# Finishing the second expert layer's output matmuls by token halves, with a signal for each half

### What does this kernel compute?

```python
def reference(x, weight, ...):               # x: (4, 3584, 192) f32
    w = softmax(weight)                      # 8 heads, 7 taps
    x = filter(x, w).reshape(14336, 192)
    # first expert layer, for tokens with x @ w_skip > 0 (others pass unchanged)
    #   out = x + gate * (relu(x @ w1[e]) @ w2[e])
    # second expert layer, for all tokens
    #   e   = argmax(x @ w_gate);  gate = softmax(x @ w_gate)[e]
    #   eom = sigmoid(x @ w_output_gate)
    #   out = gate * eom[e] * (relu(x @ w1[e]) @ w2[e])
    # w1: (8, 192, 1024), w2: (8, 1024, 192), all f32
```

### What does the change do?

In the second expert layer (m = 1) the output matmuls run over all chunks for token half 0, then over all chunks for half 1. Half 0 has a signal of its own, `y0_ready`, and so has its finished row block, `row0_ready`; the old signals now stand for half 1. ScalarE, VectorE and GpSimd wait for each half in turn, and VectorE's copy of the token numbers is moved ahead of the two sums, in both layers. The first expert layer keeps its order of matmuls.

```diff
--- before.py
+++ after.py
@@ -178,7 +178,7 @@
         w_high, w_low1, w_low2 = map(sem, ("w_high", "w_low1", "w_low2"))
 
         names = ("prep_in", "keep_in", "x_trans", "xT_ready", "x_high", "h_ready", "h_high", "h_low",
-                 "y_ready", "yrows_ready", "yT_ready", "yT_copied", "scores", "z",
+                 "y0_ready", "y_ready", "row0_ready", "yrows_ready", "yT_ready", "yT_copied", "scores", "z",
                  "e", "hot", "rank", "slots", "y_part", "copied", "sent", "step")
         mix_sems = [{n: sem(f"m{m}_{n}") for n in names} for m in range(2)]
 
@@ -472,9 +472,9 @@
 
                 def send(r, between=lambda: None):
 
-                    pool.wait_ge(s["yrows_ready"], r + (1 + m))
-                    settle(pool)
                     if m == 0:
+                        pool.wait_ge(s["yrows_ready"], r + 1)
+                        settle(pool)
                         pool.wait_ge(s["sent"], r * 32 + 16)
                         settle(pool)
                         nc.gpsimd.tensor_copy(s_rows[:], y_rows[:]).then_inc(s["copied"], 1)
@@ -488,6 +488,8 @@
                                 in_=s_rows[:, h, :], in_offset=None,
                                 bounds_check=ROWS - 1, oob_is_err=False).then_inc(s["sent"], 16)
                         else:
+                            pool.wait_ge(s["row0_ready"] if h == 0 else s["yrows_ready"], r + (1 if h == 0 else 2))
+                            settle(pool)
                             nc.gpsimd.indirect_dma_start(
                                 out=out, out_offset=bass.IndirectOffsetOnAxis(ap=out_i[:, h:h + 1], axis=0),
                                 in_=y_rows[:, h, 0:D], in_offset=None,
@@ -639,8 +641,8 @@
                 def y_half(g, s=s):
 
                     act.wait_ge(s["keep_in"], g * 16 + 16)
-                    act.wait_ge(s["y_ready"], g + 2)
                     for h in range(SUB):
+                        act.wait_ge(s["y0_ready"] if h == 0 else s["y_ready"], g + (1 if h == 0 else 2))
                         nc.scalar.mul(y_part[:, h, :], bank[Y[h]][:, 0:D],
                                       xkeep[:, h, GATE:GATE + 1]).then_inc(s["y_part"], 1)
 
@@ -977,8 +979,8 @@
 
                 def result(g, s=s, m=m):
                     dve.wait_ge(s["keep_in"], g * 16 + 16)
-                    dve.wait_ge(s["y_ready"], g + 2)
                     if m == 0:
+                        dve.wait_ge(s["y_ready"], g + 2)
                         dve.wait_ge(s["copied"], g + 1)
                         dve.wait_ge(s["yT_ready"], g + 1)
                     else:
@@ -989,13 +991,13 @@
                             nc.vector.scalar_tensor_tensor(y_part[:, h, :], bank[Y[h]][:, 0:D], gated,
                                                            xkeep[:, h, 0:D], ALU.mult, ALU.add
                                                            ).then_inc(s["y_part"], 1)
+                    nc.vector.tensor_copy(y_rows[:, :, TOK] if m == 0 else out_i[:], xkeep[:, :, TOK])
                     for h in range(SUB):
                         gated = xkeep[:, h, GATE:GATE + 1]
                         dve.wait_ge(s["y_part"], g * SUB + (h + 1))
                         nc.vector.scalar_tensor_tensor(y_rows[:, h, 0:D], bank[Y[h]][:, D:2 * D], gated,
-                                                       y_part[:, h, :], ALU.mult, ALU.add)
-                    nc.vector.tensor_copy(y_rows[:, :, TOK] if m == 0 else out_i[:],
-                                          xkeep[:, :, TOK]).then_inc(s["yrows_ready"], 1)
+                                                       y_part[:, h, :], ALU.mult, ALU.add
+                                                       ).then_inc(s[("row0_ready", "yrows_ready")[h]], 1)
 
                 if m == 0:
 
@@ -1244,7 +1246,28 @@
                         if c == 1:
                             between()
 
+                def output_by_halves(par, s, g, between):
+                    for h in range(SUB):
+                        t = slice(h * 128, (h + 1) * 128)
+                        for j in range(FC):
+                            if h == 0 and j % 2 == 0:
+                                pe.wait_ge(s["h_low"], g * PAIRS + (j // 2 + 1))
+                            both = w2[:, par, j, :, :].rearrange("p a d -> p (a d)")
+                            if j == 0:
+                                nc.tensor.matmul(bank[Y[h]][:, 0:2 * D], hh[:, j, t], both, start=True, stop=False)
+                            last = nc.tensor.matmul(bank[Y[h]][:, 0:D], hl[:, j, t], w2[:, par, j, 0, :],
+                                                    start=False, stop=False)
+                            if j > 0:
+                                last = nc.tensor.matmul(bank[Y[h]][:, 0:2 * D], hh[:, j, t], both,
+                                                        start=False, stop=(j == FC - 1))
+                            if h == 1 and j == 3:
+                                between()
+                        last.then_inc(s[("y0_ready", "y_ready")[h]], 1)
+
                 def second_layer(par, s, g, between):
+                    if s is mix_sems[1]:
+                        output_by_halves(par, s, g, between)
+                        return
                     for j in range(FC):
                         if j % 2 == 0:
                             pe.wait_ge(s["h_low"], g * PAIRS + (j // 2 + 1))
```

### Where does the old version spend its time?

The page is one execution under the profiler, slowest core; times in us unless marked ns, Lnnn a source line. Parts: engine busy times, 40 slices in busy tenths (PEclk is TensorE's granted clock), DMA queues, the critical chain, the costliest instruction groups (busy, mean ns, idle before and its releaser), DMA issues.

```text
span 1093.9 us, 31682 instructions
## 1 busy us (share of the span) xinstructions
PE 1042.1 (95%) x8511; PEld 981.7 (90%) x8512; DVE 698.5 (64%) x2234; ACT 524.9 (48%) x1180; POOL 386.6 (35%) x432
## 2 busy tenths in 40 slices
PE   7887779799999999999999999999999999999996
PEld 7665668699999999999999999999999999999996
DVE  1555677488778788878755555555656555565554
ACT  2445543244444545454455554545555455454443
POOL 3677774133332333233323232322323232232222
PEclk9999999899999999999999999999999999999998
DMA  8965245343334434344244443434444343333331
GB/s 229 280 183 159 80 105 164 91 106 80 87 84 86 111 77 104 77 102 104 49 120 93 105 94 90 114 65 105 98 102 99 65 119 82 68 65 65 60 64 45
DMA packets 249870, 111.45 MB, mean 102 GB/s; under 512 B 168715, under 2 KB 244094, under 8 KB 249848
## 3 DMA queue, kind: packets, MB, share of 16 engines
q1 hardware_dynamic: 207344, 60.88, 26.9%
q0 software_dynamic: 15424, 30.97, 8.0%
q10 hardware_dynamic: 27080, 19.36, 6.7%
HBM read 78.57 MB, written 34.28 MB: 103 GB/s over the span
## 4 chain that ended last, share of the span: by engine, by line
PE 85%; DVE 3%; issue 3%; DMA 2%; POOL 2%; SPq 2%; ACT 2%; POOLq 0%; ACTq 0%; DVEq 0%
PE bank L1241 33%; PE bank L1255 26%; PE bank L1262 12%; PE bank L1232 6%; POOL buckets L466 2%; PE bank L1210 2%; PE bank L1093 1%; ACT rows L572 1%; PE bank L1209 1%; DMA buckets<-rows,slot_i 1%; PE bank L1169 1%; SPq L241 1%; PE bank L1170 1%; PE bank L1198 1%; PE bank L1199 1%
## 5 line engine op out<-in xcount | busy, mean ns | idle before, releaser
L1255 PE MATMUL bank<-w,hh 128*128 128x384 f32 x1488 | 444.3, 361 | 0.0
L1262 PE MATMUL bank<-w,hl 128*128 128x192 f32 x1488 | 363.8, 255 | 0.0
L920 DVE SCALAR_TENSOR_TENSOR hl<-bank,hh 128x512 fp32r<-128x512 f32 x372 | 252.4, 688 | 119.7 <-ACT hh L636 118.9
L636 ACT ACTIVATE hh<-bank 128x512 fp32r<-128x512 f32 x372 | 221.5, 598 | 158.3 <-PE bank L1241 151.7
L1262 PEld LDWEIGHTS bank<-w,hl 128*128 128x128 f32 x1488 | 282.8, 191 | 0.0
L1255 PEld LDWEIGHTS bank<-w,hh 128*128 128x128 f32 x1488 | 280.2, 188 | 0.9
L491 POOL DMA_INDIRECT out<-y_rows,out_i x120 | 117.5, 979 | 386.4 <-DVE out_i L997 351.9
L1241 PE MATMUL bank<-xAh,w1h 128*128 128x256 f32 x744 | 220.9, 297 | 0.0
L1241 PE MATMUL bank<-xAh,w1l 128*128 128x256 f32 x744 | 208.4, 280 | 0.0
L1241 PE MATMUL bank<-xB,w1h 128*128 128x256 f32 x744 | 207.8, 279 | 0.0
L1241 PE MATMUL bank<-xAl,w1h 128*128 128x256 f32 x744 | 207.3, 279 | 0.0
(11 more groups left out here) (161 smaller groups left out, 1378.7 us busy)
## 6 DMA issues: line engine op xcount, KB each, us to landing
xkeep<-buckets ACTq DMA_DIRECT2D x93, 196.0 KB, 2.7
xblocks<-buckets SPq DMA_DIRECT2D x564, 32.0 KB
xwin<-x SPq DMA_DIRECT2D x16, 672.0 KB
raw<-w_all SPq DMA_DIRECT2D x56, 192.0 KB
raw<-w_all SPq DMA_DIRECT2D x56, 128.0 KB
raw<-w_all SPq DMA_DIRECT2D x112, 64.0 KB
buckets<-filler POOLq DMA_DIRECT2D x15, 196.0 KB, 3.2
out<-y_rows,out_i POOLq DMA_INDIRECT x120
```

The costliest lines, as they stand in the source:

```text
L636: nc.scalar.activation(hh[:, 2 * c:2 * c + 2, :].rearrange("p c t -> p (c t)"), bank[c][:], ACT.Relu).then_inc(s["h_high"], 1)
L920: nc.vector.scalar_tensor_tensor(hl[:, 2 * c:2 * c + 2, :].rearrange("p c t -> p (c t)"), bank[c][:], 0.0, h, ALU.max, ALU.subtract).then_ ...
L1255: return nc.tensor.matmul(bank[Y[h]][:, 0:2 * D], hh[:, j, t], w2[:, par, j, :, :].rearrange("p a d -> p (a d)"), start=(j == 0), stop=(j ...
L1262: last = nc.tensor.matmul(bank[Y[h]][:, 0:D], hl[:, j, t], w2[:, par, j, 0, :], start=False, stop=False)
```

### What were the times without the change?

| What | Value |
|---|---|
| Time, median of 3 (lowest, highest) | 1094.19 us (1093.89, 1096.08) |
| Time of the profiled execution | 1095.51 us |
| Its span in the profile | 1093.9 us |
| TensorE matmul busy | 1042.1 us (95%) |
| TensorE weight loads busy | 981.7 us (90%) |
| VectorE busy | 698.5 us (64%) |
| ScalarE busy | 524.9 us (48%) |
| GpSimd busy | 386.6 us (35%) |
| TensorE's share of the chain that ended last | 85% |
| Granted TensorE clock, mean | 0.989 of full |

### What was expected?

The prediction took TensorE to bound the second expert layer. From 1094.2 us it took off 1.3 us for the tail and added 3 us of stalls, giving 1095.9 us, range 1092.6 to 1100.5.

### What happened to the run time?

New time over old: 0.9983, so close to no change.

| | before | after |
|---|---|---|
| Time, median of 22 runs each (lowest, highest) | 1093.89 us (1091.98, 1096.08) | 1092.05 us (1089.65, 1095.20) |
| Ratio after to before, 95% interval | | 0.9983 (0.9976 to 0.9990) |
| Span of the profiled execution | 1093.9 us | 1092.6 us |
| Time of the profiled execution | 1095.51 us | 1094.20 us |
| TensorE matmul busy | 1042.1 us | 1044.6 us |

The account below looks back on a forecast made before the run.

Parts of the forecast that it names:

- gain in the tail: Behind the last matmul: only half 1's chain follows, so its scatter starts near 1087.4 instead of 1088.73, 1.3 us less, once.
- loss by stalls in the 60 output tiles: Second layer: TensorE waits 0.03 to 0.1 us per output tile for the last hl pair, 2 to 6 us, likeliest 3.
- TensorE bounds the stage: Second expert layer: matmuls run back to back, 9.19 us a tile, and the chain of waits runs along TensorE.
- any shortening of the chain behind a tile is hidden except at the end: ScalarE, VectorE and scatter chain: hidden behind TensorE in all other tiles, where its shortening is worth nothing.
- the margin of the last hl pair: Second layer: pair needed in group 7 instead of 13, so its margin falls from about 1.74 us to 0.02 us.
- TensorE's queue would need time to restart the load: Weight load after VectorE's last hl step: a queue restart, with no size of its own, was a condition of the stall.
- The way to the other side: The weight load still finds hl in time, nothing stalls, and the tail's gain alone is left: 1092.9 us or less.

Follow-up runs that it names:

- the same edit in the old order: Kernel before, with VectorE's two transposes of the next tile's x put ahead of the last hl pair in the second layer's loop: 1095.76 us, one execution.
- The two delayed kernels: Changed kernel, with a 128x160 VectorE write or the next x's two transposes ahead of the last hl pair: 1096.50 us and 1107.82 us, one execution each.
- the tiny write: Changed kernel with one small VectorE write ahead of the last hl pair in each of the second layer's 58 loop tiles: 1090.89 us, one execution.

### Why was the prediction wrong?

The forecast was 1095.9 us (1092.6 to 1100.5): 1.3 us of gain in the tail, 3 us of loss by stalls in the 60 output tiles. The time is 1092.05 us beside 1093.89 us, faster by 1.84 us and just under the range.

The main cause of the outcome is the tail behind the last matmul, worth 1.33 us. With half 0 finished and signalled early, its row block is ready 0.40 us behind the last matmul's start, and the last scatter starts 2.55 us behind that start instead of 3.88 us. With the order of matmuls alone and no early signal that distance stays 3.88 us and the time is 1094.14 us beside 1093.77 us; with the signals alone in the old order it is 3.19 us. Another 0.2 us comes from a tile period of 9.1833 us instead of 9.1867 us (the order alone has it too, the signals alone do not), which makes 1.5 us, inside the measured interval of 1.1 to 2.6 us. The remaining 0.3 us can't be told from scatter. The index copy was moved in the first expert layer as well, and no run has that alone.

Point by point:

- That TensorE bounds the stage, and that any shortening of the chain behind a tile is hidden except at the end: right. The period moved by 0.0033 us of 9.19.
- That the margin of the last hl pair nearly vanishes: right. A tile has 16 groups of output matmuls, one for each chunk and half; the last two chunks of `hl`, VectorE's rest part, are needed from group 7 in the new order and from group 13 in the old. In the changed kernel the first load of that pair starts 0.03 us late. With the pair delayed by 0.11 us the kernel loses 0.08 us a tile, with 0.32 us it loses 0.29 us in one tile read and 0.30 us on average (1107.82 us in one execution), while the same edit in the old order loses nothing (period 9.1867 us).
- That a late load would stall TensorE by 0.03 to 0.1 us a tile, 3 us in all: wrong, and this is the step that failed. The load did come 0.03 us late, and the stall was none. I held the load's usual start (0.18 us ahead of its matmul) to be the latest one that does no harm. It is not: the load that began 0.14 us ahead still served its matmul on time. The trace of before could have told that, in the first layer of the same tile, where matmuls follow one another every 0.12 us and a load begins only 0.11 us ahead of its matmul:

```profile
1052.67 0.19 PEld L1241 LDWEIGHTS bank<-xB,w1h 128*128 128x128 f32 x1
1052.78 0.28 PE L1241 MATMUL bank<-xB,w1h 128*128 128x256 f32 x1
```

  So a margin must be counted to the latest harmless start. If a lead of 0.11 us is enough, a load with a usual lead of 0.18 us may come 0.07 us late; 0.03 us of that is used, and I estimate 0.04 us left. The two delayed kernels measured 0.03 us. Over 60 repetitions an error of 0.05 us in such a margin is 3 us, more than the whole effect.
- That TensorE's queue would need time to restart the load: no such time is seen. The load followed VectorE's end by 0.05 us in the changed kernel (1082.01, 1082.06), and by 0.05 us too where TensorE truly waited (887.50, 887.55). The Trainium skill, page "TensorE: Matmul & The Clock Gate", section "Architectural detail: the array is 16× 32×32, not 1× 128×128", says that TensorE's queue can pull weight loads ahead of matmuls in flight. The trace agrees in that the two overlap: the load at 1082.06 starts 0.05 us behind the start of a matmul (1082.01).
- That the tail brings 1.3 us: right in size, 1.33 us measured, but partly by luck. The forecast let only half 1's own chain set the end, with its row ready near 1086.2 us and its scatter near 1087.4 us, and gave no reason for the 1.2 us between them. The row was ready at 1086.14 us, and 0.87 us behind it, at 1087.01 us, the scatter could have started. It started at 1087.42 us because GpSimd begins its two scatters 1.28 us apart, and half 0's had started at 1086.14 us. Half 0 was to be ready during the second half's matmuls; it was ready 0.40 us behind the start of the last one, at 1085.27 us. So half 0's row block, not half 1's, sets the end.
- The way to the other side that the forecast named (nothing stalls, the tail's gain alone is left, 1092.9 us) is what happened, and it should have been the likeliest case. The measured time lies 0.85 us below even that: 0.3 us of it is there because the forecast started from 1094.2 us, the median of three runs, where 22 runs give 1093.89 us; 0.2 us is the shorter period, which the forecast had allowed for without a row; the rest is within the scatter.

### What carries over to other kernels?

When a change makes an operand needed earlier on the engine that bounds the kernel, count the margin to the latest start that still does no harm, read from a stretch of the trace where the same instructions stand closest together, not to the start that they happen to have. A margin of hundredths of a microsecond is a sharp edge: here there is no loss with 0.03 us left, and all delay beyond that is paid in every tile (0.08 us for 0.11 us, 0.29 us for 0.32 us). Where another engine bounds the steady flow, as TensorE here, a split of the last stage into parts with their own signals pays once, at the end, by what the last engine of the chain (here GpSimd's scatters) can start sooner. The signals alone brought 0.69 us of it, and with the parts finished one after the other it was 1.33 us. Every engine of the chain must then be free to take up the first part: here VectorE was not, and did work for a next tile first.

### What did the runs show of the hardware that was not expected?

- A weight load that starts 0.03 us late is absorbed whole. Its lead over its matmul can fall from 0.18 to 0.14 us with the matmul on time; in the first layer the usual lead is 0.11 to 0.12 us.
- GpSimd's two scatters of 128 rows start 1.27 to 1.28 us apart, though each takes 0.97 us in the profile (1086.14 and 1087.42; 1086.22 and 1087.49 with the signals alone), and the first starts 0.87 us behind the end of the VectorE step that it waits for (1085.27, 1086.14).
- The order by halves has a tile period 0.0033 to 0.0035 us shorter (9.1833 and 9.1832 us against 9.1867 us in all three kernels of the old order). Nearly all of it lies in the output matmuls: from the first to the last one's start it takes 4.383 us in the changed kernel, 4.384 us with the order alone and 4.387 us before, on average over 58 tiles. The reason stays open; staying in one bank for 16 groups' matmuls was not tested apart from the rest of the order. The run with the tiny write had 9.1807 us, also open.
- Whole times of one kernel lie up to 6 us apart (23 runs of the kernel before: 1091.62 to 1097.74 us), and much of that arises ahead of this stage: the 37th tile's subtraction starts at 557.72 us in the kernel with the tiny write (1090.89 us) and at 560.88 us in the changed kernel (1094.20 us), which are the same program up to this stage, while 57 tiles then take the same time within 0.4 us unless the pair is held up in them. For changes of a tenth of a per cent the distance between two marks in the trace tells more than the total.
- In the profile an instruction of 0.06 us put ahead of another on VectorE delayed it by only about 0.01 us, and one of 0.19 us by about 0.11 us. Durations of neighbours overlap (949.49 + 0.69 covers the write at 949.52), so a delay has to be read from the next one's end, not from the duration of what was put in.
- Of TensorE's matmuls only starts are used above, not ends. The Trainium skill, page "Perfetto Trace Analysis", section "Tensor Engine Instruction (MATMUL, LD_WEIGHTS)", says that their end times are estimated from the instruction's size and a delay of SBUF. Nothing in these runs can show that; the rows of matmuls here do overlap (1082.20 + 0.25 is beyond 1082.29).
